# Recurrence: score products as column tiles, and products with 128x128 weights that stream the columns of all heads

## The diff under test

The three score products (L, RV, RU) become four products each, one per chunk: 32 columns of weights, the same chunk's 32 columns of every head, and the four results side by side in the partitions. The mask is then applied to a [128, heads, 32] result, read once for each of the four chunks of the destination. The products with a matrix of 128x128 as weights (values, and the two sums of outputs) stream the columns of all heads of the unit for every head, and what drains them picks each head's own 40 columns. `advance(s, 1)` to `advance(s, 3)` each move one place back in TensorE's order.

```diff
-        def heads(t):
-            return t.rearrange("p (j x) -> p j x", x=D)
+        def own_heads(o, nh):
+            w = (nh + 1) * D
+            return o[:, 0:nh * w].rearrange("p (j x) -> p j x", x=w)[:, :, 0:D]
...
             def scores(a, which):
...
-                mm(cols(o, P, nh, P), l, r, start=True, stop=True).then_inc(full, 1)
+                for c in range(CPB):
+                    q = slice(c * C, (c + 1) * C)
+                    m = mm(cols(o[q, :], C, nh, C), l[:, q], r[:, :, q], start=True, stop=True)
+                m.then_inc(full, 1)
 
             def values(m_):
                 u, g = unit(m_)
-                o = cols(bank(("LV", m_)), P, HEADS[g], D)
+                R = RW[g]
+                o = cols(bank(("LV", m_)), P, HEADS[g], R)
...
-                    hd = RMAX * g + j * D
-                    m = mm(o[:, j, :], lmat[:, m_ % 2, j, :], vtok[:, u % 2, hd:hd + D], start=True, stop=True)
+                    m = mm(o[:, j, :], lmat[:, m_ % 2, j, :], vtok[:, u % 2, RMAX * g:RMAX * g + R], start=True, stop=True)
...
             def reads(y):
...
-                mm(cols(o, P, nh, P), nut[0:R, y % 2, :], rmask[0:R, y % PR, 0:nh, :], start=True, stop=True)\
-                    .then_inc(full, 1)
+                for c in range(CPB):
+                    q = slice(c * C, (c + 1) * C)
+                    m = mm(cols(o[q, :], C, nh, C), nut[0:R, y % 2, q], rmask[0:R, y % PR, 0:nh, q], start=True, stop=True)
+                m.then_inc(full, 1)
...
             def outputs(y):
...
-                    mm(o[q, 0:R], pack2[0:R, y % P2, REC, q], snt[0:R, y % 2, c, 0:R], start=True, stop=False,
-                       skip_group_check=True)
+                    mm(own_heads(o[q, :], nh), pack2[0:R, y % P2, REC, q],
+                       snt[0:R, y % 2, c, 0:R].rearrange("p (j x) -> p j x", x=D), start=True, stop=False, skip_group_check=True)
                 from_v(("RV", y))
                 for j in range(nh):
-                    mm(o[:, j * D:(j + 1) * D], rvmat[:, y % RING, j, :], kbc[:, y % RING, 0, j * D:(j + 1) * D],
+                    mm(o[:, j * R:(j + 1) * R], rvmat[:, y % RING, j, :], kbc[:, y % RING, 0, 0:R],
                        start=False, stop=False, skip_group_check=True)
                 from_v(("RU", y))
                 for j in range(nh):
-                    m = mm(o[:, j * D:(j + 1) * D], rumat[:, y % 2, j, :], kbc[:, y % RING, 1, j * D:(j + 1) * D],
+                    m = mm(o[:, j * R:(j + 1) * R], rumat[:, y % 2, j, :], kbc[:, y % RING, 1, 0:R],
                            start=False, stop=(j == nh - 1), skip_group_check=True)
...
-                if live(s):
-                    advance(s, 1)
                 if live(a):
                     scores(a, "RV")
                 if live(s):
-                    advance(s, 2)
+                    advance(s, 1)
                 if live(m_):
                     solve(m_)
                 if live(s):
-                    advance(s, 3)
+                    advance(s, 2)
                 if live(y):
                     reads(y)
+                if live(s):
+                    advance(s, 3)
...
             def masked(dst, step, nh):
-                o = got(step)[:, 0:nh * P].rearrange("p (j t) -> p j t", t=P)
-                v.tensor_tensor(dst, o, cmask[:, :].unsqueeze(1).to_broadcast([P, nh, P]), ALU.mult).then_inc(free_v, 1)
+
+                o = got(step)[:, 0:nh * C].rearrange("p (j t) -> p j t", t=C)
+                to = [P, nh, CPB, C]
+                m = cmask[:, :].rearrange("p (c t) -> p c t", t=C)
+                v.tensor_tensor(dst.rearrange("p j (c t) -> p j c t", t=C), o.unsqueeze(2).to_broadcast(to),
+                                m.unsqueeze(1).to_broadcast(to), ALU.mult).then_inc(free_v, 1)
```

More of the change, by code:

```diff
@@ L623, in _ @@
                     R, nh = RW[g], HEADS[g]
-                    o = got(("LV", m_))[:, 0:R].rearrange("p (j e) -> p j e", e=D)
-                    cp(alv[:, m_ % 2, 0:nh, D:2 * D], o, ACT.Copy).then_inc(free_a, 1)
+                    cp(alv[:, m_ % 2, 0:nh, D:2 * D], own_heads(got(("LV", m_)), nh), ACT.Copy).then_inc(free_a, 1)
                 for f in small_units(k):
@@ L770, in _ @@
                     R = RW[g]
-                    o = got(("Y", y))[:, 0:R]
+                    o = own_heads(got(("Y", y)), HEADS[g])
                     if y >= 3:
                         dve.wait_ge(y_out[y % 3], y // 3 * 16)
-                    v.tensor_tensor(ystage[:, y % 3, 0:R], o, scalet[:, y % (RING + 1), 0:R], ALU.mult).then_inc(free_v, 1)
+                    v.tensor_tensor(ystage[:, y % 3, 0:R].rearrange("p (j x) -> p j x", x=D), o,
+                                    scalet[:, y % (RING + 1), 0:R].rearrange("p (j x) -> p j x", x=D), ALU.mult).then_inc(free_v, 1)
                 for x in prep_units(k)[1:]:
```

## The computation

```python
B, H, S, D = r.shape                      # 4, 8, 768, 40
state = np.zeros((B, H, D, D))
for t in range(S):
    y[:, :, t] = np.einsum('bhd,bhde->bhe', rt, state)
    Sa = np.einsum('bhde,bhe->bhd', state, at)
    state_decay = state * wt[:, :, None, :] - np.einsum('bhd,bhe->bhde', Sa, bt)
    state = state_decay + np.einsum('bhd,bhe->bhde', vt, kt)
x = y as (B, S, H*D)
x = attention and expert mixture of x     # not touched
out = token and channel mixer of x        # not touched
```

## Where the time went without the edit

| | |
|---|---|
| time, median of 3 | 1387.08 us |
| profiled execution, its own time | 1388.01 us |
| its span | 1386.2 us |
| TensorE busy (matmuls) | 1241.8 us, 90% |
| VectorE busy | 666.3 us, 48% |
| ScalarE busy | 480.9 us, 35% |
| GpSimd busy | 328.5 us, 24% |
| mean granted TensorE clock | 0.966 |

### Its profile

How to read it: one execution, slowest core, us unless ns; L and a number is a source line. 1 busy time by engine, 2 the same in 40 slices (tenths; PEclk the granted TensorE clock), 3 DMA queues, 4 the chain that set the end, 5 groups by cost and what they waited for, 6 DMA issues and landing times.

```text
span 1386.2 us, 28306 instructions
## 1 busy us (share of the span) xinstructions
PE 1241.8 (90%) x10762; PEld 1026.2 (74%) x10762; DVE 666.3 (48%) x1788; ACT 480.9 (35%) x1403; POOL 328.5 (24%) x552
## 2 busy tenths in 40 slices
PE   1289999999999999999776898899988998989998
PEld 0167777777777777777665688788887888879898
DVE  6666555556555444444356335452354523545211
ACT  5243333333333322222344333342433424334211
POOL 4238538448348146100053000000000000000000
PEclk9999999999999999999678999999999999999999
DMA  7463263362452331212212100001000010000000
GB/s 154 135 123 101 78 144 78 89 135 75 105 131 74 90 82 36 78 44 82 73 43 83 35 1 11 1 11 44 1 11 1 11 44 1 10 1 10 11 10 20
DMA packets 124919, 78.57 MB, mean 57 GB/s; under 512 B 92684, under 2 KB 117252, under 8 KB 124788
## 3 DMA queue, kind: packets, MB, share of 16 engines
q1 hardware_dynamic: 124788, 76.76, 22.2%
HBM read 62.58 MB, written 14.16 MB: 55 GB/s over the span
## 4 chain that ended last, share of the span: by engine, by line
PE 39%; DVE 6%; ACT 4%; issue 2%; DMA 0%; SPq 0%; ACTq 0%; DVEq 0%
PE bank L1008 20%; PE ybank L1008 9%; PE bank L1153 2%; ACT qks L1290 2%; DVE qks L1410 2%; PE bank L1138 2%; PE sbank L1127 1%; PE sbank L1128 1%; DVE mx L1445 1%; PE ybank L1229 1%; ACT probs L1303 1%; DVE h L1464 1%; ACT h L1310 1%; DVE on L1458 1%; PE bank L1166 0%
## 5 line engine op out<-in xcount | busy, mean ns | idle before, releaser
L1008 PE MATMUL bank<-us,wc 128*128 128x256 f32 x1152 | 163.0, 297 | 1.3 <-DVE h L1464 1.3
L1008 PEld LDWEIGHTS bank<-us,wc 128*128 128x128 f32 x1152 | 153.7, 203 | 3.6 <-DVE h L1464 2.0
L1008 PE MATMUL ybank<-wc,h 128*128 128x320 f32 x864 | 149.4, 321 | 0.0
L1464 DVE SCALAR_TENSOR_TENSOR h<-bank,h 128x512 fp32r<-128x512 f32 x72 | 49.8, 692 | 189.4 <-ACT h L1310 189.4
L1008 PEld LDWEIGHTS ybank<-wc,h 128*128 128x128 f32 x864 | 133.0, 195 | 0.2
L1303 ACT ACTIVATE probs<-sbank,nm 128x128 f32<-128x128 f32 (+5 forms) x84 | 53.3, 634 | 163.7 <-DVE nm L1446 163.7
L713 DVE SCALAR_TENSOR_TENSOR stt<-cbank,total,bd 120x120 f32<-120x120 f32 (+1 forms) x198 | 66.3, 335 | 65.9 <-PE cbank L499 60.8
L345 POOL TENSOR_TENSOR amask<-pack,hm 120x384 f32<-120x384 f32 (+1 forms) x66 | 53.5, 812 | 179.5 <-PE rot L444 179.1
L499 PEld LDWEIGHTS cbank<-stt,phi 120*120 120x120 f32 (+1 forms) x374 | 53.5, 181 | 53.4 <-DVE stt L713 46.6
L382 POOL TENSOR_TENSOR invs<-invs,outer 128x31 f32<-128x31 f32 (+15 forms) x155 | 86.2, 556 | 12.1
L1410 DVE TENSOR_TENSOR qks<-bank,qks 64x384 fp32r<-64x384 f32 x96 | 53.3, 555 | 73.7 <-ACT qks L1290 72.8
(11 more groups left out here) (152 smaller groups left out, 2745.3 us busy)
## 6 DMA issues: line engine op xcount, KB each, us to landing
pack<-in_em SPq DMA_DIRECT2D x17, 720.0 KB, 6.2
rmask<-in_rz SPq DMA_DIRECT2D x60, 180.0 KB, 2.6
pack<-in_em SPq DMA_DIRECT2D x60, 120.0 KB, 2.2
decay<-in_wz SPq DMA_DIRECT2D x17, 255.0 KB, 3.4
vtok<-in_vn SPq DMA_DIRECT2D x6, 640.0 KB, 4.9
probs<-x_scratch SPq DMA_DIRECT2D x4, 960.0 KB, 5.3
out<-yst SPq DMA_DIRECT2D x24, 160.0 KB, 1.9
x_scratch<-ystage SPq DMA_DIRECT2D x60, 60.0 KB, 1.6
```

Of the source, the lines that this page charges most:

```text
L1008: m = nc.tensor.matmul(o, l, rr, start=first and n == 0, stop=last and n == len(pairs) - 1)
L1464: v.scalar_tensor_tensor(h2[:, i % 3, 1, :, :], o, 0.0, f(h2[:, i % 3, 0, :, :]), ALU.max, ALU.subtract)\
```

## On the chip

Change in run time: -3.9%.

The kernel after the change took 1335.14 us, the median of 4 runs (1331.27 to 1338.54); in the same comparison the kernel before took 1388.07. The ratio is 0.961, with a 95% interval of 0.959 to 0.9635. The profiled execution has a span of 1329.5 us (1386.2 before); TensorE is busy in 1160.4 us of it, against 1241.8.

A forecast was written before the change was run, and what follows sets the result against it. TensorE, busy 99.64 of 100 us at a granted clock of 1.00, sets the round's length. Gains of 17 + 21 = 38 us, less about 3 us for the columns, give 1352 us, range 1328 to 1374 us.

The forecast's parts named there:

- the tiles take 1.16 us from a round: Three score products on TensorE: holding time falls from 2.06 to 0.90 us a round, with four column tiles at 0.30 us.
- a gain of only 0.45 us in the 38 rounds with a scan: Outputs wait 0.4 to 0.5 us for VectorE's scan and mask of rumat, leaving 0.45 us a round, 17 us in all.
- 0.85 us in some 25 rounds without a scan: Recurrence rounds without a prefix scan on VectorE: each gains 0.85 us, 21 us in all.
- the wider products cost 0.05 to 0.1 us a round: 18 TensorE passes stream 120 columns instead of 40, paced by the weight load: 0.05 to 0.1 us a round.
- if not hidden, 1428 us: Rival: the 18 passes' extra columns cost 1.27 us a round, 80 us in all, about 1428 us; chance of slower 0.07.

## Looking back

### Why the prediction was right, and where its sizes were off

**The main cause.** Where one score product of 384 columns held TensorE 0.65 to 0.75 us, its four column tiles hold it 0.19 us (L) and 0.28 (RV), on the engine that set the round's length; the third product, the reads, went from 0.65 to 0.50, with a wait for VectorE in it. A round with a scan fell from 9.22 to 8.40 us, one without from 8.77 to 7.97, and VectorE's last product for the recurrence's output started at 617.1 us instead of 672.1. With the score products put back to one of 384 columns each and the rest of the change kept, the kernel took 1385.76 us against 1388.28 before: all but 2.5 of the 53 us were gone.

**Forecast: the tiles take 1.16 us from a round, of which some comes back as waits.** Right in kind. Each tile product was sized at 0.30 us by a small product that stood ahead of a state step (403.79 to 404.09 us of the profile before). Ahead of such a step the RV tiles do take 0.28; but ahead of other tiles, as the L tiles and that same small product stand after the change, it is 0.19 and 0.16.

**Forecast: a gain of only 0.45 us in the 38 rounds with a scan, since the outputs would wait 0.4 to 0.5 us for VectorE's mask of rumat (the RU scores).** This sum was mis-sized: these rounds gained 0.82 us where undisturbed, 27.1 us in all instead of 17. The wait is there and costs about its size, but it is 0.24 us on TensorE at 404 us of the profile after (11.0 us over 35 waits). With the mask put ahead of the scan, a round fell from 8.40 to 8.10 us and the kernel took 1321.78, 13 us less. The larger part of the error is what left TensorE's queue beyond the 1.16 us: 0.25 us in the L tiles and the small product, as said, and 0.17 in the solving behind the RV scores, which gave way after 0.81 us before, with a wait for VectorE's state in it, and after 0.64 now. The chain of state steps, at whose end the mask stands on VectorE, started sooner by the same: its second step came 0.93 us behind the first (400.30 to 401.23) where the prediction's prices, 0.29 for the step and 0.30 for each of the three products between, make 1.19. I shortened TensorE's work and moved VectorE's chain too little with it.

**Forecast: 0.85 us in some 25 rounds without a scan.** Close: 0.80 us in most of them. With the state steps put back to their old places these rounds took 8.42 us instead of 7.97, and the kernel 1343.03: the order is worth 8 us of the 53, nearly all of it here.

**Forecast: the wider products cost 0.05 to 0.1 us a round, hidden behind their weight loads; if not hidden, 1428 us.** Right in size: six passes of 120 columns take 0.82 us (0.76 with 40), and a round at full clock took 7.90 us with narrow and 7.97 with wide products.

**What the prediction left out: what the wide products are there for.** It priced them as a small cost, took TensorE's full clock for granted and never asked what happens without them; that the clock stayed is the part of its success that it did not earn. With the tiles kept and the products with 128x128 weights streaming a head's own 40 columns again, the granted clock fell to 0.50 for some 280 us of an execution, and the kernel took 1391 to 1681 us; with the tiles put alone into the kernel before, 1576 to 1703 us, at 0.50 in nearly all rounds of the one execution that left a trace. With tiles and wide products the clock was 1.00 from 100 to 600 us, with the new and with the old order of the state steps. So the tiles bring the gain, and the wide products keep it: without them no execution was faster than the median before, 1388 us. This is shown by two pairs of kernels, 1335 against 1391 to 1681 us and 1343 against 1576 to 1703, that differ in the columns of these products, their place in the bank and their drains alone. What in it holds the clock is not shown; nor is it shown why the clock fell and came back where it did.

**What else is open.** The first output came 4.8 us earlier, 96.8 us instead of 101.6, of which the forecast said nothing. In the two profiled executions the round of 91 to 98 us before ran at a granted clock of 0.52 and its counterpart after, 89 to 95 us, at 1.00. In the profiles of the six variants the first output came at 96.5 to 103.2 us, so this part need not be the change's.

### What to carry to other kernels

Size a short product by the one that will stand behind it: here four column tiles gave way after 0.16 to 0.19 us ahead of other tiles and after 0.28 ahead of a state step. When work is taken off a busy engine, move the whole chain on the other engine that starts behind it by the same amount before charging a new wait at its end. And before work that looks wasted is left out of a TensorE stage, compare the granted clock with and without it: here the part that looked like a cost of 0.07 us a round decided between 1335 us and a median of 1566.

### What the runs showed of the hardware that was not expected

TensorE lost its full clock while it was busy with hardly a pause. In the kernel with tiles and narrow products the only wait of its matmuls in the seven microseconds ahead of the fall was 0.38 us long; with the tiles alone none is listed ahead of the fall at 375.25 us, and TensorE was busy in 99.94 of 100 us at a granted clock of 0.50, round after round. The time that an engine is shown busy does not tell its clock: at 1.00 the kernel with wide products had TensorE busy in 94.68 of 100 us.

The Trainium skill (TensorE: Matmul & The Clock Gate, section "HAM oscillation — how this bites in real kernels") lays the loss of the clock to waits in which TensorE idles. The traces here do not bear that out as the only way: these two falls had no wait or one of 0.38 us ahead of them, and hundreds of microseconds of full busy time passed at the lower clock.
